# The first block of the second experts, gathered and split inside the part of the first experts

### What is the reference?

```python
f = lb + (1 - lb) * sigmoid(f_logit)             # 1: gated scan over the sequence
h = f[:, t] * h + (1 - f[:, t]) * x[:, t]
...
# 2: 8 experts, each takes at most N // 8 tokens, greedily by score
h = np.maximum(x[mask] @ w1[e], 0.0);  out[mask] = h @ w2[e]
...
# 3: 8 experts, each token goes to the expert of its highest score
expert_idx = np.argmax(logits, axis=1)
h = np.maximum(xe @ w1[e], 0.0);  out[mask] = gate_w[mask, None] * (h @ w2[e])
```

### What was edited?

Four things are edited. `xg2` (the second experts' row buffer), its semaphore, and `xh`, `xl` are allocated once and used by both parts. DVE makes the plan in two pieces: first `start`, `shift` and `step`, then the rows of the first 8 of 89 blocks; after that `c.plan`, then, past a wait for `scatter_issued`, the other 81. POOL, after the last scatter has landed, issues the two gathers of the second experts' first block straight from `c.rows_i`; PE transposes it into `tP` and `bank`, ACT and DVE make the high and low parts. All this is before the end of the block of the first experts. The second experts' part loses its own gather, transposes and split of block 0 and counts its semaphores up instead.

```diff
+FIRST_PLANNED = 8
+    c.xg2 = sb("xg2", [P, T2, ROW])
+    c.xg2_gathered = ctx.enter_context(nc.semaphore("xg2_gathered"))
+def allocate_turned(nc, c, ctx):
+    sb = lambda n, s, d: ctx.enter_context(nc.sbuf_tensor(n, s, d))
+    c.xh = [sb(f"xh{b}", [P, DH, CH], F32R) for b in range(2)]
+    c.xl = [sb(f"xl{b}", [P, DH, CH], F32R) for b in range(2)]
...
@@ POOL, end of the first experts
             scatter_before(BLOCKS1)
+            pool.sem_inc(scatter_issued, 1)
             pool.wait_ge(gathered, 16 * TPC * (BLOCKS1 + 1))
+            pool.wait_ge(zero_stored, 16)
+            pool.wait_ge(first_rows_known, 1)
             pool.wait_ge(scattered, 16 * TPC * (BLOCKS1 + 1))
+            for k in range(T2):
+                pool.indirect_dma_start(c.xg2[:, k, :].bitcast(I32), None, dst[:, :],
+                                        bass.IndirectOffsetOnAxis(ap=c.rows_i[:, k:k + 1].bitcast(U32), axis=0)
+                                        ).then_inc(c.xg2_gathered, 16)
@@ PE
             ranks(BLOCKS1)
+            pe.wait_ge(ranks_read, BLOCKS1 + 1)
+            pe.wait_ge(c.xg2_gathered, 16 * T2)
+            for d, into in enumerate((tP, bank)):
+                for k in range(T2):
+                    t = pe.transpose(into[:, k * P:(k + 1) * P], c.xg2[:, k, d * P:(d + 1) * P], c.ident[:])
+                t.then_inc(next_turned, 1)
@@ ACT
             exponentials(BLOCKS1)
+            act.wait_ge(xl_ready, DH * (BLOCKS1 + 1))
+            for d, turned in enumerate((tP, bank)):
+                act.wait_ge(next_turned, d + 1)
+                act.copy(xh[0][:, d, 0:C2], turned[:, 0:C2]).then_inc(next_high, 1)
@@ DVE: the plan; plan_rows(lo, hi) holds the old operations (begun, part, of_block, held, row_f,
@@ c.rows_i, c.skip) on blocks lo to hi
+            plan_rows(0, FIRST_PLANNED)
+            dve.sem_inc(first_rows_known, 1)
+            st.do(dve.tensor_copy(plan_f[:, 0:E], upto[:]))
+            st.do(dve.tensor_copy(plan_f[:, E:2 * E], start[:]))
+            st.do(dve.tensor_copy(c.plan[:], plan_f[:]))
+            dve.wait_ge(scatter_issued, 1)
+            plan_rows(FIRST_PLANNED, NB)
+            for d, turned in enumerate((tP, bank)):
+                dve.wait_ge(next_high, d + 1)
+                dve.tensor_tensor(xl[0][:, d, 0:C2], turned[:, 0:C2], xh[0][:, d, 0:C2].bitcast(F32), ALU.subtract)
@@ the second experts: buffers, and what is counted up in place of block 0's work
-        xg = sb("xg", [P, T2, ROW])
-        xh = sb("xh", [P, DH, C2], F32R)
-        xl = sb("xl", [P, DH, C2], F32R)
+        xg = c.xg2
+        xh = c.xh[0][:, :, 0:C2]
+        xl = c.xl[0][:, :, 0:C2]
...
             pool.sem_inc(split, 4)
-            gather(0, True)
             gather(1)
...
-            pe.wait_ge(gathered, 16 * T2)
-            for d in range(DH):
-                bring_half(0, d)
+            pe.sem_inc(x_turned, DH)
...
-            for d in range(DH):
-                high_half(0, d)
+            act.sem_inc(xh_ready, DH)
...
-            for d in range(DH):
-                low_half(0, d)
+            dve.sem_inc(xl_ready, DH)
```

More of the change, by code:

```diff
@@ L647, in route_and_experts @@
         idx = sb("idx", [P, TPC], I32)
-        xh = [sb(f"xh{b}", [P, DH, CH], F32R) for b in range(2)]
-        xl = [sb(f"xl{b}", [P, DH, CH], F32R) for b in range(2)]
+        xh, xl = c.xh, c.xl
         hh = [sb(f"hh{b}", [P, CH], F32R) for b in range(2)]
@@ L759, in route_and_experts @@
         zero_stored = sem("zero_stored")
+        first_rows_known = sem("first_rows_known")
+        next_turned = sem("next_turned")
+        next_high = sem("next_high")
+        scatter_issued = sem("scatter_issued")
         ready = sem("ready")
@@ L1607, in _ @@
             st.do(dve.tensor_tensor(start[:], upto[:], blocks[:], ALU.subtract))
[L1608 to L1612, removed]
             st.do(dve.scalar_tensor_tensor(out=shift[:, 0, :], in0=start[:], scalar=-float(C2), in1=region[:],
@@ L1618, in _ @@
             st.do(dve.tensor_tensor(step[:, :, 1:E], shift[:, :, 1:E], shift[:, :, 0:E - 1], ALU.subtract))
[L1619 to L1629, removed]
+            def plan_rows(lo, hi):
+                n, here, tiles = hi - lo, slice(lo, hi), slice(lo * T2, hi * T2)
+                each = lambda ap: ap.unsqueeze(2).to_broadcast([P, E, n])
+                to_tiles = lambda ap: ap.unsqueeze(2).to_broadcast([P, n, T2])
+                in_tiles = lambda tile: tile[:, tiles].rearrange("p (n k) -> p n k", k=T2)
+                st.do(dve.tensor_tensor(begun[:, :, here], c.colf[:, here].unsqueeze(1).to_broadcast([P, E, n]),
+                                        each(start[:]), ALU.is_ge))
+                for q in range(2):
+                    st.do(dve.tensor_tensor(part[:, :, here], begun[:, :, here], each(step[:, q, :]), ALU.mult))
+                    st.do(dve.tensor_reduce(of_block[:, q, here], part[:, :, here].rearrange("p e n -> p n e"), AX.X, ALU.add))
+                st.do(dve.tensor_tensor(in_tiles(held), in_tiles(c.slotf), to_tiles(of_block[:, 1, here]), ALU.is_lt))
+                st.do(dve.tensor_tensor(in_tiles(row_f), in_tiles(c.slotf), to_tiles(of_block[:, 0, here]), ALU.add))
+                st.do(dve.scalar_tensor_tensor(out=row_f[:, tiles], in0=row_f[:, tiles], scalar=-float(E * N),
+                                               in1=held[:, tiles], op0=ALU.add, op1=ALU.mult))
+                st.do(dve.tensor_scalar(c.rows_i[:, tiles], row_f[:, tiles], float(E * N), None, ALU.add))
+                skip_tiles = slice(T2 + lo * T2, T2 + hi * T2)
+                st.do(dve.tensor_scalar(c.skip[:, skip_tiles], held[:, tiles], -SKIP, SKIP, ALU.mult, ALU.add))
@@ L1656, in experts_top1 @@
         idx_ready = sem("idx_ready")
-        gathered = sem("gathered")
+        gathered = c.xg2_gathered
         x_turned = sem("x_turned")
@@ L1690, in _, with gather @@
         def _(pool):
[L1691 to L1696, removed]
+            def gather(i):
+                pool.wait_ge(x_turned, DH * i)
+                pool.wait_ge(meta_kept, i)
+                pool.wait_ge(gathered, 16 * T2 * i)
+                alone(pool, passed)
                 pool.tensor_copy(idx[:], c.rows_i[:, bass.ds(i * T2, T2)]).then_inc(idx_ready, 1)
-                pool.wait_ge(idx_ready, i + 1)
+                pool.wait_ge(idx_ready, i)
                 alone(pool, passed)
```

2 lines of the change are left out of this document (1 added, 1 removed).

### What did one profiled run look like?

The page is one execution under the profiler, slowest core; times in us unless marked ns, Lnnn a source line. Parts: engine busy times, 40 slices in busy tenths (PEclk is TensorE's granted clock), DMA queues, the critical chain, the costliest instruction groups (busy, mean ns, idle before and its releaser), DMA issues. The chain is left out here.

```text
span 2420.5 us, 51866 instructions
## 1 busy us (share of the span) xinstructions
PE 2268.7 (94%) x18040; PEld 2114.1 (87%) x18041; DVE 1383.2 (57%) x3375; ACT 810.4 (33%) x2027; POOL 952.2 (39%) x1036
## 2 busy tenths in 40 slices
PE   7883699999999999999999869999999999999997
PEld 7882588888888888888898769999999999999997
DVE  8887876776767677686644433333343333333332
ACT  4440324242332424233333223333333333333332
POOL 5550233333333333333433353535353535335333
PEclk9995699999999999999999979999999999999999
DMA  7894111121211112121221131122121212111111
GB/s 275 289 315 150 53 43 64 42 69 40 71 41 45 66 40 68 42 71 38 77 79 42 43 101 47 42 78 77 43 76 45 78 44 73 47 44 42 41 46 37
DMA packets 86191, 182.95 MB, mean 76 GB/s; under 512 B 14318, under 2 KB 50929, under 8 KB 86066
## 3 DMA queue, kind: packets, MB, share of 16 engines
q0 software_dynamic: 31872, 85.58, 11.4%
q1 hardware_dynamic: 40722, 82.34, 9.7%
q10 hardware_dynamic: 13472, 13.37, 2.0%
HBM read 118.94 MB, written 64.13 MB: 76 GB/s over the span
## 5 line engine op out<-in xcount | busy, mean ns | idle before, releaser
L1853 DVE SCALAR_TENSOR_TENSOR m_hl<-m_hP,m_hh 128x256 fp32r<-128x256 f32 x664 | 274.9, 424 | 531.5 <-ACT m_hh L1812 460.3
L1812 ACT ACTIVATE m_hh<-m_hP 128x256 fp32r<-128x256 f32 x664 | 247.3, 384 | 514.8 <-PE m_hP L1763 510.8
L1085 ACT ACTIVATE m_hh<-m_hP 128x512 fp32r<-128x512 f32 (+1 forms) x320 | 189.8, 593 | 628.2 <-PE m_hP L956 617.0
L824 POOL DMA_INDIRECT y_rows<-spare,m_dest x164 | 182.0, 1110 | 537.4 <-DVE m_dest L1424 488.9
L1384 DVE SCALAR_TENSOR_TENSOR m_hl<-m_hP,m_hh 128x512 fp32r<-128x512 f32 (+1 forms) x320 | 218.5, 683 | 272.0 <-ACT m_hh L1085 253.4
L814 POOL DMA_INDIRECT spare<-h_rows,m_idx x164 | 192.0, 1171 | 56.9 <-issue 37.5
L1701 POOL DMA_INDIRECT m_xg<-y_rows,m_idx x170 | 167.9, 988 | 101.4 <-POOL m_idx L1697 69.5
L1712 POOL DMA_INDIRECT out_dram<-m_rows,m_dest x166 | 168.0, 1012 | 50.6 <-issue 50.6
L1697 POOL COPY m_idx<-rows_i 128x2 int32 (+1 forms) x85 | 15.6, 183 | 409.9 <-ACT m_meta L1816 389.2
L1774 PE MATMUL m_yP<-w_1h,m_hh 128*128 128x256 f32 x672 | 140.7, 291 | 1.3 <-DVE m_hl L1853 1.2
L1774 PE MATMUL m_yP<-w_0h,m_hh 128*128 128x256 f32 x656 | 137.4, 291 | 0.0
(11 more groups left out here) (297 smaller groups left out, 5693.4 us busy)
## 6 DMA issues: line engine op xcount, KB each, us to landing
spare<-in_moe_w_dram SPq DMA_DIRECT2D x32, 1024.0 KB, 6.1
f_in<-in_f_logit_dram SPq DMA_DIRECT2D x39, 512.0 KB, 4.5
x_in<-in_x_dram SPq DMA_DIRECT2D x39, 512.0 KB, 5.3
h_rows<-rows ACTq DMA_DIRECT2D x25, 512.0 KB, 4.5
h_rows<-spare SPq DMA_DIRECT2D x14, 512.0 KB, 6.2
m_xg<-y_rows,m_idx POOLq DMA_INDIRECT x170
out_dram<-m_rows,m_dest POOLq DMA_INDIRECT x166
spare<-h_rows,m_idx POOLq DMA_INDIRECT x164
```

The source lines that it names most:

```text
L824: pool.indirect_dma_start(dst[:, :], bass.IndirectOffsetOnAxis(ap=dest[:, k:k + 1].bitcast(U32), axis=0), rows[(i - 1) % 2][:, k, 0:ROW].b ...
L1085: act.activation(hh[f % 2][:, tokens(i)], hP[f % 2][:, tokens(i)], ACT.Relu).then_inc(hh_ready, 1)
L1812: act.activation(hh[f % AHEAD][:], hP[f % AHEAD], ACT.Relu).then_inc(hh_ready, 1)
L1853: dve.scalar_tensor_tensor(out=hl[f % AHEAD][:], in0=hP[f % AHEAD], scalar=0.0, in1=hh[f % AHEAD][:].bitcast(F32), op0=ALU.max, op1=ALU.su ...
```

### What were the times without the change?

| | us |
|---|---|
| median of 3 runs (lowest, highest) | 2422.51 (2422.20, 2423.68) |
| the profiled execution: its own time | 2422.26 |
| the same: span from first to last instruction | 2420.5 |
| PE busy, share of the span | 94% |
| mean granted TensorE clock | 0.973 of full |

### Faster or slower?

The kernel needs nearly the same time, 0.13% less.

| | before, us | after, us |
|---|---|---|
| median of 22 runs each (lowest, highest) | 2422.78 (2421.51, 2425.73) | 2420.11 (2418.36, 2422.53) |
| ratio of after to before, 95% interval | | 0.9987 [0.9981, 0.9993] |
| the profiled execution: its own time | 2422.26 | 2420.34 |
| the same: span | 2420.5 | 2418.6 |

The change takes 2.67 us off by the medians, 0.11%; the ratio of 0.9987 would make it 3.1 us. Forecast were 5.4 us and 2417.1 us; the measured median lies in the range, 3.0 us above the forecast, and the change counts as the same by the bound of 0.2%, which had the largest chance (0.50).

A forecast was written before the change was run, and what follows sets the result against it. PE, busy 94% of the span, bounds the kernel except at the seam, whose block end POOL's drain sets. First `up` 6.05 us earlier, less 0.6 for the clock, makes 5.4 us: 2417.1 us, range 2414.6 to 2421.0.

The forecast's parts named there:

- Step 1: Between the block's release and the first `up`: 10.25 us shrinks to 2.4 us, so 7.85 us are removed.
- Step 2: DVE's plan in two pieces at the seam: ends at 1398.4, 1.3 us later than before, covered by POOL's drain.
- Step 3: POOL's last scatter: four issues of 0.98 us end at 1392.0 instead of 1393.25, and it lands at 1393.4.
- Step 4: POOL's two new gathers: issued at 1396.4, nothing taken for contention with DVE's plan, 0 to 1.2 us in the range.
- rival of the port lock: At the seam, gathers wait for DVE's plan and are issued at 1400.7, 4.3 us later: 2421.4 us; 7% chance.
- Step 5: Block 0's transposes and split: PE starts 1.84 us after the issue, DVE ends at 1400.3, under POOL's drain.
- Step 6: POOL's drain at the block's end: 8.9 us from the last issue's end, release at 1405.4, 1.8 us later than before.
- a drain that waits: Rival: POOL's drain at the block's end waits for the gather's landing, release 1.4 us later, 2418.5 us; 28% chance.
- one that runs beside the gather: Rival: POOL's drain at the block's end counts from some 1394.7, ending 2.0 us earlier: 2415.0 us; 8% chance.
- Step 7: TensorE's clock after the second experts' first `up`: 0 to 1.25 us lost at half speed, 0.6 us taken.
- What else moves: 1.1 us is left: Second experts' third gather: landed at 1444.1 for transposes at 1448.21, 4.1 us of room, 3 used, 1.1 left.
- third gather comes late: Rival in the second experts: slower weight loads or splits use up the room, PE waits about 2 us: 2419.1; 5%.

The follow-up runs named there:

- e3: The changed kernel with POOL's drain left out at the end of the first experts' block; 2412.35 us, ratio 0.9963 to before.
- e4: The kernel before with POOL's drain left out at the end of the first experts' block; 2413.92 us, ratio 0.9970 to before.
- e9: The changed kernel with POOL waiting for its two gathers to land before the first experts' block ends; 2418.48 us, one run.
- e2: The kernel before with only the changed kernel's buffers, keeping its own order of work; 2421.26 us, ratio 1.0006 to before.
- e8: The kernel before with 32 unused bytes at the head of the first experts' buffers; 2422.53 us, ratio 1.0007 to before.
- e10: The kernel before with 64 unused bytes at the head of the first experts' buffers; 2421.65 us, one run.
- e5: The changed kernel again, unchanged, on another chip; 2417.83 us, ratio 0.9990 to before.
- e7: The changed kernel with the second experts' second weights loaded earlier and POOL's drain left out; 2411.70 us, ratio 0.9960 to before.

### Why was the prediction right, and where it was not?

**The reading of the seam held.** POOL's drain set the block's end, before and after (e3, e4).

- *Step 1.* From release (1409.2) to first `up` (1411.73) it is 2.5 us, forecast 2.4.
- *Step 2.* 3.6 us are added to the forecasts here and in steps 3 to 5. Rows known at 1394.4 (forecast 1394.2), plan through at 1402.7 (1402.0). `scatter_issued` held nothing: the long operations began at 1395.35, before the last issue ended.
- *Step 3.* The fourth issue ends at 1395.67 (1395.6).
- *Step 4.* Issued at 1400.30 (1400.0): the two take 0.99 and 1.18 us beside the plan's long operations, 0.2 us for contention where 0 was taken and 1.2 was the bound. The rival of the port lock falls as it was priced, with a block until the end of the plan; what did hold up an issue stands below the list.
- *Step 5.* PE begins 1.87 us after the issue (1.84); DVE ends at 1404.1 (1403.9), under the drain.
- *Step 6.* The drain ends 8.7 us after the issue (8.9). e9 shows that the landing adds nothing to it. The rivals with a drain that waits, one that runs beside the gather and one that pays twice all fall.
- *Step 7.* TensorE stayed at 1.2 GHz for 4.7 us after the first `up`, against 3.4 before, as forecast (0.6 us). But that is no effect of the change: the executions with before's order show 3.4 to 6.0 us (before, e2, e4, e8, e10), those with the new order 3.6 to 5.9. The term should have been nothing, with a spread of about 1.3 us for half-speed time.

**What holds up an issue (steps 3 and 4).** Of the two gathers only the first began beside a reduction of one input, as step 4 had it. The second began beside L1653, which has two inputs, and ended 0.84 us after it. The two long scatters of the earlier trace rows ended 0.86 us after L1611 and L1620, not some 0.5 as step 3 read. That is no accident of the plan: in before's trace 64 of POOL's 664 indirect issues take over 1.1 us, up to 2.27. Every one of them began while a DVE operation with both inputs in SBUF ran (L1355, L1196, L1156, L1372, L1611, L1620), and ended 0.82 to 1.06 us after that operation. The other 600 take 0.95 to 1.03 us, among them all 76 that began beside L1853, one of whose inputs is in PSUM. So POOL is held up until such an operation ends, but by that one operation alone.

The rule of the Trainium skill, page SBUF — State Buffer, section "SBUF: two separate sides", weighed in step 4, is for a DVE operation in a two-port mode, and names a copy of fp32 within SBUF as one. The operations here are comparisons, products and reductions (TENSOR_TENSOR, TENSOR_REDUCE), so these rows do not test it on the case that it names. By an estimate from the ratio of 3.1 to 0.62 us that the same page of the Trainium skill gives in its section on a bandwidth-pool intuition, worked out for both gathers, the last would have been issued near 1404.2 on the prediction's clock, not near the plan's end at 1398.4.

**The sum was right for the seam, -5.7 against -6.05, and wrong for the kernel, by what lay outside it.** Of the prediction's own three signs of being wrong, two came: an issue stretched beside the plan, if by 0.2 us alone, and PE waited, 0.88 us, within the first three blocks of the second experts. The third, a drain that ends past 1407, came only by the 3.6 us by which everything is later.

The step that failed first is "What else moves: 1.1 us is left". It was the sentence "so landed at 1444.1" that was mis-sized: it took 1.84 us for a landing that shares the queues with 2 MB of weights and takes 5.5. The same paragraph had the number, 5.63 us of the earlier trace rows, and used it for the second gather but not for the third. POOL's own delay against PE it put at 3 us; it was 2.2 (28.4 to 30.6 us after the first `up`). The rival "third gather comes late" (5%, 2 us) is what happened, at 0.8 to 1.2 us.

What no step had is the place of the buffers. That `xg2`, `xh` and `xl` are allocated once was put at nothing, without a word. It cost 1.8 to 2.8 us in the first part and gave some back in the second: 0.9 us over all by e2's median, whose interval of -0.7 to +3.6 does not exclude nothing. Against e2, which has the same buffers, the new order's seam is 6.5 us shorter (34.1 to 27.6) and its second part 2.4 us longer (987.1 to 989.4 in e5), so the order alone is worth 4.1 us; less 0.9 that makes 3.2, where 2.7 and 2.8 were measured. Of the 2.4 us 1.05 is the third gather. The rest is another wait for a gather, near 1780, which is in every kernel: 1.4 us in e2 and 2.75 in e5. Over all profiles it is 1.4 to 2.8 us, 1.4 to 2.2 with before's order and 2.0 to 2.8 with the new one; whether the order has a part in it is not shown.

The range held because its upper end, 2421.0, reached to such rivals, not because the forecast's own range (2416.1 to 2418.4) did. The account of the seam was earned; that the median still fell inside the range was in part luck, since one of the two losses was in no rival.

### What carries over to other kernels?

Ask of every block's end which engine's drain ends it: here POOL's, after indirect DMAs, was worth 6.4 us by itself (e4), more than twice what the whole change gained, and where every transfer is awaited by a semaphore it can be left out. When a stall goes, price the next transfer by one that shares the queues with the same neighbours, not by the fastest of its kind. A change that only moves or shares buffers is not free: compare the durations of untouched matmuls before and after, and try the same order with the old buffers before judging the order.

### What did the runs show of the hardware?

- 32 bytes of shift change untouched matmuls: medians of 393/389/389 ns became 393/395/393 in the `up` matmuls of 128x512 and 128x480. From start to start all 1920 took 3.6 us more in sixes, and PE's busy time in that part grew by 3.3 us (e8 against before).
- POOL's drain after indirect DMAs takes 8.56 us (before) to 9.22 us (end of e3, e4, e7), and a DMA in flight that lands 1.9 us after its issue adds nothing: it ended 8.73 us past the issue with one in flight (after), and took 8.72 us when it had landed (e9). Where POOL had issued none it was 0.34 us.
- An indirect DMA's issue on POOL is held up by a DVE operation with both inputs in SBUF that runs when it begins: all 64 issues over 1.1 us in before's trace began so and ended 0.82 to 1.06 us after that operation, where the other 600 take 0.95 to 1.03 us. One input in PSUM (L1853) or a reduction of one input (L1654 of after) did not do it.
- The last of two indirect gathers of 128 rows, counted from the end of its issue, lets PE start 1.84 to 1.97 us later when alone (after and the kernels made from it) and 4.2 to 5.7 us later beside a load of 2 MB (e3's third gather and e9's; before's first 4.7, after's third 5.5).
